# Pooled attention with a mixer: four of sixteen on-chip moves handed from SyncE to ScalarE, with ScalarE's step reordered

**Profiler page.** How to read it: one execution, slowest core, us unless ns; L and a number is a source line. 1 busy time by engine, 2 the same in 40 slices (tenths; PEclk the granted TensorE clock), 3 DMA queues, 4 the chain that set the end, 5 groups by cost and what they waited for, 6 DMA issues and landing times. The chain is left out here.

```text
span 891.8 us, 15630 instructions
## 1 busy us (share of the span) xinstructions
PE 861.2 (97%) x5888; PEld 678.8 (76%) x5888; DVE 436.8 (49%) x496; ACT 360.1 (40%) x671; POOL 297.0 (33%) x208
## 2 busy tenths in 40 slices
PE   4789999999999999999999999999999999999998
PEld 3566666766666766666657999999999999899997
DVE  5867877777877777878516213212212212212111
ACT  4656666666666666666414421111111111111110
POOL 3675775555775555770037520000000000000000
PEclk9999999999999999999999999999999999999999
DMA  5898888898888898985658000000000000001001
GB/s 203 221 240 223 221 221 210 239 257 219 230 210 223 233 252 226 228 218 136 154 169 285 1 1 36 1 1 36 1 1 35 0 0 35 0 0 35 1 0 36
DMA packets 47746, 112.31 MB, mean 126 GB/s; under 512 B 10336, under 2 KB 14432, under 8 KB 47712
## 3 DMA queue, kind: packets, MB, share of 16 engines
q1 hardware_dynamic: 34464, 73.30, 30.9%
q10 hardware_dynamic: 13248, 38.54, 15.8%
HBM read 50.46 MB, written 4.72 MB: 62 GB/s over the span
## 5 line engine op out<-in xcount | busy, mean ns | idle before, releaser
L540 DVE TENSOR_REDUCE neg_max<-trio 128x1 f32<-128x1152 f32 x144 | 194.3, 1349 | 70.5 <-PE trio L310 70.2
L854 DVE SCALAR_TENSOR_TENSOR hT<-trio,hT 128x384 fp32r<-128x384 f32 x96 | 53.6, 558 | 274.4 <-ACT hT L798 274.4
L431 ACT ACTIVATE probs<-trio,neg_max 128x1152 f32<-128x1152 f32 x144 | 175.4, 1218 | 20.3 <-DVE stage L550 12.4
L711 PE MATMUL trio<-w_hi,hT 128*128 128x512 f32 x576 | 179.1, 392 | 0.0
L798 ACT ACTIVATE hT<-trio 128x384 fp32r<-128x384 f32 x96 | 47.2, 491 | 306.3 <-PE trio L700 306.3
L349 PE MATMUL solo<-pT,v_keysA 128*64 128x256 f32 x576 | 160.9, 391 | 2.7 <-DMA pT<-stage 2.7
L349 PE MATMUL solo<-pT,v_keysB 128*64 128x256 f32 x576 | 160.9, 391 | 0.0
L550 DVE STREAM_TRANSPOSE stage<-probs 128x768 f32<-128x768 f32 x144 | 139.3, 968 | 25.1 <-DMA pT<-stage 24.9
L700 PE MATMUL trio<-uT_hi,w_hi 128*128 128x384 f32 x384 | 131.0, 341 | 0.0
L700 PE MATMUL trio<-uT_lo,w_hi 128*128 128x384 f32 x384 | 129.4, 337 | 0.0
L700 PE MATMUL trio<-uT_hi,w_lo 128*128 128x384 f32 x384 | 128.8, 335 | 0.0
(11 more groups left out here) (84 smaller groups left out, 1301.9 us busy)
## 6 DMA issues: line engine op xcount, KB each, us to landing
pT<-stage SPq DMA_DIRECT2D x256, 120.0 KB, 3.3
pT<-stage SPq DMA_DIRECT2D x256, 96.0 KB, 5.1
w_raw<-in_moe_w_ch_dram SPq DMA_DIRECT2D x16, 512.0 KB, 9.7
q_rawA<-in_q_dram ACTq DMA_DIRECT2D x14, 576.0 KB, 6.3
q_rawB<-in_q_dram ACTq DMA_DIRECT2D x14, 576.0 KB, 7.2
k_rawA<-in_k_dram ACTq DMA_DIRECT2D x16, 384.0 KB, 7.3
k_rawB<-in_k_dram ACTq DMA_DIRECT2D x16, 384.0 KB, 7.2
v_keysA<-in_v_dram ACTq DMA_DIRECT2D x16, 288.0 KB, 3.8
```

What stands on the lines that cost most here:

```text
L431: nc.scalar.activation(probs[(p + t) % 2][:, :].rearrange("p (c n) -> p c n", c=3), score_banks(p, t), ACT.Exp, bias=neg_max[:, t:t + 1], ...
L540: nc.vector.tensor_reduce(neg_max[:, t:t + 1], score_banks(p, t), XY, ALU.max, negate=True).then_inc(max_ready, 1)
L711: mm = pe.matmul(ps_acc[:, n, :], hT[:, a, f % 2, n * P:(n + 1) * P], w2[b][:, f, :], start=(f == 0 and e == 0), stop=(f == NF - 1 and e = ...
L854: nc.vector.scalar_tensor_tensor(out=hT[:, 1, f % 2, :], in0=ps_h[:, f % 2, 0:C3], scalar=0.0, in1=hT[:, 0, f % 2, :].bitcast(F32), op0=AL ...
```

**Timings so far.**

| | us |
|---|---|
| median of 3 runs (lowest, highest) | 897.7 (895.18, 897.9) |
| the profiled execution's own time | 893.62 |
| its span in the profile | 891.8 |
| TensorE matmul busy (share of the span) | 861.2 (97%) |
| VectorE busy | 436.8 (49%) |
| ScalarE busy | 360.1 (40%) |
| GpSimd busy | 297.0 (33%) |

**Computes.**

```python
def _attn_ref(q, k, v):            # 4 x 8 heads, 1152 keys, 64 per head
    q_pool = q.reshape(B, H, S // 2, 2, D).mean(axis=3)          # 576 queries
    scores = scale * np.matmul(q_pool, k.transpose(0, 1, 3, 2))
    scores = scores - np.max(scores, axis=-1, keepdims=True)
    attn = np.exp(scores)
    attn = attn / (np.sum(attn, axis=-1, keepdims=True) + 1e-09)
    return np.matmul(attn, v)

def _moe_ref(x, U, V, w_ch1, w_ch2):                             # x: 4, 576, 512
    h = x.transpose(0, 2, 1) @ U @ V
    u = x + h.transpose(0, 2, 1)
    return u + np.maximum(u @ w_ch1, 0.0) @ w_ch2
```

**Change tried.** ScalarE issues the first four of each batch's sixteen moves: those of w = 1 in step 0 of the next pair, those of w = 0 in step 4. SyncE issues the other twelve. ScalarE's loads move from steps 1 to 6 to steps 4 to 8, both v loads in step 4. The exponential of step t + 1 stands ahead of the copy of step t. The half tile of the two heads (`ps_halves`), made before by two matmuls with 128 output rows each, is made by two with 64 output rows each, in two column tiles of TensorE, and normalised by one ScalarE instruction in place of two.

```diff
-            LOADS_AT = {1: "vA", 2: "vB", 3: "qA", 4: "qB", 5: "kA", 6: "kB"}
+            BY_ACT = 4
+            LOADS_AT = {4: "v", 5: "qA", 6: "qB", 7: "kA", 8: "kB"}
...
-                    for a, c in ROUTES:
+                    for a, c in ROUTES[BY_ACT:]:
                         sp.dma_start(pT[w][c * BLOCK:(c + 1) * BLOCK, a, 0:LATE_KTS, :, :]
...
                     for x in range(2):
-                        at = MIX * P - x * HALF
-                        mm = pe.matmul(ps_halves[:, x * D:(x + 1) * D], oT[:, at:at + P],
+                        mm = pe.matmul(ps_halves[x * HALF:(x + 1) * HALF, 0:D], oT[:, MIX * P:SQ],
                                        ident[:, x * D:(x + 1) * D], start=True, stop=True)
...
-                    for x in range(2):
-                        rows = slice(x * HALF, (x + 1) * HALF)
-                        op = nc.scalar.activation(X[rows, MID, bass.ds(i, 1), :].rearrange("p o d -> p (o d)"),
-                                                  ps_halves[rows, x * D:(x + 1) * D], ACT.Copy,
-                                                  scale=inv_sum[rows, MID:MID + 1])
-                    op.then_inc(x_ready, 1)
+                    nc.scalar.activation(X[:, MID, bass.ds(i, 1), :].rearrange("p o d -> p (o d)"),
+                                         ps_halves[:, 0:D], ACT.Copy, scale=inv_sum[:, MID:MID + 1]
+                                         ).then_inc(x_ready, 1)
+
+                def move(i, p, w):
+                    if w == 0 and not (isinstance(i, int) and i == 0):
+                        act.wait_ge(out_full, 2 * i - 1)
+                    act.wait_ge(staged, NQT * i + (4, NQT)[w])
+                    for a, c in ROUTES[0:BY_ACT]:
+                        act.dma_start(pT[w][c * BLOCK:(c + 1) * BLOCK, a, 0:LATE_KTS, :, :]
+                                      .rearrange("p k s n -> p (k s n)"),
+                                      stage[w][a * BLOCK:(a + 1) * BLOCK, c, :, :, :]
+                                      .rearrange("p k s n -> p (k s n)")).then_inc(moved[w][p], 16)
...
                     for t in range(NQT):
-                        softmax(i, p, t, first)
                         if t in COPY_AT and not first:
                             copy_out(i - 1, COPY_AT[t])
                         if t == 0 and not first and not (isinstance(i, int) and i == 1):
                             normalise_halves(i - 2)
+                        if t < MID:
+                            softmax(i, p, t + 1, first)
                         copy_probs(i, t, first)
+                        if t == MID and not last:
+                            softmax(i + 1, 1 - p, 0, False)
                         if t == 0 and not first:
                             guard_sums(i - 1, 1 - p)
+                            move(i - 1, 1 - p, 1)
+                        if t == 4:
+                            move(i, p, 0)
...
+                softmax(0, 0, 0, True)
                 each_pair(act, pair)
                 normalise_halves(PAIRS - 2)
                 guard_sums(PAIRS - 1, 1)
+                move(PAIRS - 1, 1, 1)
```

More of the change, by code:

```diff
@@ L95, in pooled_attention_mixer @@
             stage = [sb(f"stage{w}", [P, 4, LATE_KTS, SLOTS[w], BLOCK]) for w in range(2)]
-            oT = sb("oT", [P, SQ + HALF])
+            oT = sb("oT", [P, SQ])
             v_ab_raw = q_raw[0]
@@ L218, in _ @@
                                         base=0, pattern=[[-1, P]], channel_multiplier=1).then_inc(ident_set, 1)
-                nc.gpsimd.memset(oT[:, SQ:SQ + HALF], 0.0).then_inc(zeros_set, 1)
                 pool.wait_ge(q_in[1], 16)
@@ L380, in _ @@
                 pe.wait_ge(ident_set, 1)
-                pe.wait_ge(zeros_set, 9)
+                pe.wait_ge(zeros_set, 8)
                 scores(0, 0, 0, begin=True)
```

**Estimate beforehand.** TensorE was taken to set the pace in the attention half, the change adding work on ScalarE. The terms, 11 - 2 - 2 - 3 = +4 us, gave a forecast of 902 us, range 886 to 914.

**Effect.** Run time stayed within half a per cent, up by 0.5%.

The changed kernel took 900.84 us (median of 18 runs, 896.4 to 903.96) against 896.37 us for the kernel before beside it (18 runs, 891.96 to 901.5): a ratio of 1.005, 95% interval 1.0033 to 1.0067. It is slower by half a per cent. Ratios are formed from fast runs alone; of all runs told of here one counts as slow, that of 1055.62 us with the order undone.

What follows compares the result with a forecast made beforehand.

Steps and rivals of the forecast that it cites:

- +11 us for DMA issues on ScalarE: Attention pairs: issues delay ScalarE's copies, 0.6 us lost at step 6, about 0.2 in step 2; 0.8 us in 14 pairs.
- 2 us for the half tile and short waits: Given back in the pairs: half of the halves' 0.66 us and short exponential waits, mostly swallowed by step 0 issues.
- 2 us at the end of the attention: Very end of the attention: about 2 us of TensorE's waits is the last moves landing, given back by the change.
- 3 us in the first pair: First pair: 3 us given back, because the earlier exponential is on the path there.
- The main cause: Step 4: four moves and two v loads issued by ScalarE delay the copy that step 6's transposes need, 0.6 us lost.
- about one microsecond: Step 4: the free time ScalarE was said to have there for the six issues.
- The gains: In the pairs: half tile and short exponential waits together give back 2 us in all.
- half of 0.66 us: Half tile of each pair: the share of the halves' 0.66 us expected back.
- The ends: Ends of the attention: 2 us given back at the end and 3 us in the first pair.
- SyncE's queue: Step 4: VectorE's wait for moves ends before TensorE runs dry, so a shorter queue buys little except at the end.

**Why the prediction was right in its total and wrong in its parts.**

The forecast was 902 us, slower, from a sum of +11 us for DMA issues on ScalarE, less 2 us for the half tile and short waits, 2 us at the end of the attention and 3 us in the first pair. A step is counted here from one step's three transposes on TensorE to the next step's; means are over pairs 2 to 14 of one profile. Measured: 900.84 us, ratio 1.005 (1.0033 to 1.0067).

**The main cause, right.** Six DMA issues in a row in step 4 of every pair, four moves and two v loads, hold ScalarE's stream for 3.8 us (216.57 to 220.37 in one pair, 3.77 in the mean). The next exponential starts late, the copy behind it later, and TensorE's transposes of step 6 wait: 3.64 us for the step in place of 2.79. Taking only the four moves away from step 4 gave 889.5 us, ratio 0.9912 (0.9873 to 0.9951); taking only the two v loads away gave 888.91 us, ratio 0.9904 (0.9875 to 0.9934). In both, step 6 was back at 2.79 us. So step 4 has room for either and not for both.

**The issues, too short and too late, which nearly cancelled.** The prediction put four moves at 2.0 us and the two loads at 0.9. The four moves took 2.64 us (216.57 to 219.21), a median of 616 ns each, the loads 0.9 us as expected, with 0.25 us between them. But the forecast also let the issues begin later, at 216.2 behind the running copy, 1.4 us before the transposes of step 5 in the pair of the kernel before that it counted in:

```profile
217.62 0.55 PE L328 MATMUL solo<-ident,probs 128*128 128x128 f32 x3
```

In the changed kernel they began 2.15 us before these transposes (216.57, with the transposes at 218.72), while the exponential was still running; it ended at 216.85. So the forecast had the issues end 1.5 us after these transposes, and they ended 1.62 us after them. The loss in step 6 is 0.85 us where 0.6 was forecast, because the issues ended 0.14 us later and because 0.2 us went by before the exponential and 0.14 between the copy and the transposes, where the forecast had 0.1 us and nothing (means over the pairs). Step 4 also had more room than the "about one microsecond" of the prediction: 3.77 us of issues cost 0.85, so about 2.9 us fitted, an estimate from these two numbers. In step 2 the four moves of step 0 cost 0.28 us where 0.2 was forecast (2.85 us, and 2.57 with all moves back on SyncE); against the kernel before, step 2 lost 0.15. The 0.85 and the 0.15 make 1.0 us a pair, 13 us over 13 pairs. The Trainium skill, page "DMA: Bandwidth & Descriptors", section "Issuing engines are not separate DMA queues", says that starting DMAs from more engines saves only the sequencer's time to start them, which is usually small beside the DMA. The trace agrees in proportion (616 ns to issue against about 3 us to land), but four such issues, 2.64 us, are nearly as long as a step of TensorE, 2.8 us.

**The gains, far too small.** The step that failed is the 2 us for the half tile and the short waits, which the issues of step 0 were to swallow for the most part. Step 0 gained 0.47 us a pair, steps 1 and 3 another 0.17: 0.64 times 13 is 8 us. Little was swallowed, for step 2, where the issues of step 0 are felt, lost only 0.15 us. The 0.47 us are the half tile's alone: put by itself into the kernel before, it gives the same step 0, 3.20 us. The prediction had put it at half of 0.66 us, 0.33; the matmuls behind the half tile began 0.59 us after its start before the change and 0.17 us after its start now, 0.42 us sooner.

**The ends, wrong.** The 5 us given back in the first pair and at the end did not come. The 2 us at the end rested on a misread row: TensorE's one long wait for the moves in the kernel before, 2.07 us of the 2.7, stands in pair 1, and behind the last transposes it waited for ScalarE, as it does after the change (1.02 and 0.67 us there). TensorE's timeline in the kernel before (start, duration, instruction, idle before):

```profile
54.87 0.43 PE L349 MATMUL solo<-pT,v_keysA 128*64 128x256 f32 x1 [2.07 <-DMA pT<-stage]
...
438.69 0.55 PE L328 MATMUL solo<-ident,probs 128*128 128x128 f32 x3 [1.00 <-ACT probs L431]
439.90 0.63 PE L376 MATMUL solo<-ident,oT 128*128 128x64 f32 x4 [0.67 <-ACT pT L441]
```

The first pair, pair 0, grew from 24.51 to 28.33 us, and in none of the kernels with the earlier exponential was it clearly shorter than before (24.48 to 30.32 us): TensorE's waits for the exponential there, 5.7 us before, gave way to waits for the copy behind it, 3.4 us after the change. Pair 1 fell from 30.26 to 26.66 us; before, it held the 2.07 us wait and a stretch at half clock, and after the change such a stretch fell into pair 0. So pair 2 begins at 70.2 us where it began at 70.0. Only the profile with the moves of step 4 back on SyncE had no such stretch, and its two pairs took 50.50 us against 54.77 before and 54.99 with the whole change. How much of that the clock makes and how much the moves stays open. After the last transposes the changed kernel lost another 1.1 us: TensorE was busy only 0.79 us of 2 and then ran at half clock for 3.4 us. The windows of the changed kernel there:

```profile
442.00:444.00 2.00, 0.79 (x6) 0.34 (x4) 1.63 (x3) 1.30 (x4) 0.00 (x0) 1.00 0.00 0
444.00:446.00 2.00, 1.52 (x14) 1.22 (x16) 0.21 (x1) 0.75 (x3) 0.00 (x0) 0.81 0.41 94
446.00:448.00 2.00, 2.00 (x7) 0.73 (x4) 0.00 (x0) 0.00 (x0) 0.00 (x0) 0.50 1.01 268
```

(The column before the last two is the granted clock.) The kernel before had the same lull, 0.64 us busy of 2, and no such fall, nor had the profile with the moves of step 4 back on SyncE; from the last transposes to the end these two took 453.1 and 452.8 us. The four with the fall (the changed kernel, the v loads back, the half tile alone, all moves back) took 454.2 to 454.5. Why the clock falls in some is not shown; it is not part of the cause.

So the total was met by luck, though the cause was right: the loss was 2 us larger than forecast, the gains in the pairs some 6 us larger, and the ends that were to give 5 us gave nothing. In the two profiles, whose spans differ by 5.7 us, the 13 middle pairs account for 3.8 us (0.29 us each), 0.2 us lies in the first two pairs, 0.7 in the last pair and 1.1 behind it.

**SyncE's queue, half right.** The prediction said that a shorter queue of moves buys little. With all sixteen moves back on SyncE, and the rest of the change kept, the kernel took 885.47 us, ratio 0.9871 (0.9832 to 0.9911): the moves on ScalarE are nearly all cost, 0.83 us in step 6 and 0.28 us in step 2 of each pair (3.64 against 2.81, 2.85 against 2.57), and gain 0.09 us in step 5 (2.80 against 2.89). A pair took 25.92 us in place of 26.91. But the reason given, that the wait for the moves ends before TensorE runs dry, held with no margin: the half tile alone, which only shortens step 0, made the kernel before slower, 911.36 us, ratio 1.0162 (1.0122 to 1.0202), with TensorE waiting 16.3 us for moves. With the moves left on SyncE, the later loads and the earlier exponential together were enough to take that wait away; which of the two does it was not separated.

**The order, a help.** A copy queued behind an exponential is what TensorE waits for in the trace, so the new order looks guilty. With the order alone undone the kernel took 1044.81 us, ratio 1.158 (1.1494 to 1.1666): then the issues stand before the very exponential that TensorE needs next, TensorE waits 95.3 us for exponentials, and on top of that its clock falls to half during or after many of these waits, 0.912 in the mean. The order itself costs nothing in that step: with the order kept and all moves back on SyncE step 6 took 2.81 us, against 2.79 before. Whether it gains anything where ScalarE issues no moves was not run.

**What to carry to other kernels.**

A DMA issue is work of the engine that issues it, though a profile shows it as idle time: add the issues up per step and compare them with the slack of that step, not with the engine's busy share (38% here). When several small changes come together, time them apart and together: here the half tile alone lost 1.6%, the whole change lost 0.5%, and the change without the moves on ScalarE gained 1.3%. A label on a wait is the last known event; check whether that event ended when the wait did. And before a total of waits is given a place in the program, look up where its longest one stands.

**What the runs showed of the hardware.**

A move of 32 partitions and 96 or 120 KB took 507 ns at the least and 592 ns in the median to issue on SyncE, 514 and 616 ns on ScalarE, where a v load of 128 partitions and 288 KB took 334 and 388 ns: the time to issue does not follow the bytes. The issues ran while ScalarE computed: the first began 0.28 us before the running exponential ended, and the next exponential began only 0.2 us after the last issue. A single wait of TensorE of 2.46 us (with the order undone) and one of 1.75 us (with the half tile alone) each went with a stretch of some microseconds at a granted clock of 0.50, which began 0.4 us before the first ended and 0.1 us after the second. With the order undone this came back pair after pair and went with a loss of 15.8% where I had expected 6 to 8%. Waits of 1.0 and 0.67 us close together, at the end of the attention, went with such a stretch in four of seven profiles and without one in three.
